# Holding the transpositions of x of the last eight chunks for the routing stage

## The chip, the core and the metric

The kernel runs on one core of a Trainium2 chip. The metric is the device time of one execution in microseconds (us). Five engines work side by side: TensorE (matmuls, in the rows PE, with its weight loads as PEld), VectorE (DVE), ScalarE (ACT), GpSimd (POOL) and SyncE (SP), which issues most of the DMA transfers. Each runs its own list of instructions in order; semaphores make one wait for another. [...]

## What is computed

Three layers, one behind the other, on 2 sequences of 768 tokens:

```python
attn = linear_attention(q, k, v, lam)          # 8 heads of 64, with decay lam
x = attn.transpose(0, 2, 1, 3).reshape(2, 768, 512)
logits = x @ w_gate                             # 8 experts
gate = sigmoid(x @ w_local)
# token s takes its best expert if s == 0 or gate < 0.5, else the expert of token s - 1
y[s] = softmax(logits[s])[e] * (relu(x[s] @ w1[e]) @ w2[e])
# last layer, with y_prev = y one token back
out = sigmoid(mix(y, y_prev, mu_r) @ w_r) * (relu(mix(y, y_prev, mu_k) @ w_k) ** 2 @ w_v)
```

## The kernel before, in words

**The attention loop** goes over 12 chunks of 128 tokens (`NT` = 12, six a sequence). For chunk t TensorE does, in this order (lines 998 to 1008): `scores(t + 1)` (L943), `update(t)` of the state (L956), `within_chunk(t)` (L967), `from_state(t)` (L977), then for the chunk before it `x_logits(t - 1)` (L985) and `x_transposes(t - 1)` (L992). The last chunk of a sequence has no update, its first no state. The attention output of a chunk comes out in bank `psO` with its 512 features on the partitions (128 x 4 x 128). ScalarE copies it to one of two buffers `xT` (`xT_copy`, L472). The router's logits are four matmuls with `xT` as weights; the four transpositions of `xT` into bank `psX` turn x back to rows of tokens, ScalarE copies these to `keep` (`keep_copy`, L476), and a DMA on ScalarE's own queue stores them in `x_dram` (`store_x`, L480).

VectorE does in a chunk: the scores times the decay (`AT`, two halves, L667), the decayed old state (`dstate`, L678), the new state (L690), the scaled q (`qsT`, L673) and the copy of the logits (L697). GpSimd makes the decayed k (`kdec`, L394). Beside that the loop prepares the first expert's weights: each of eight raw chunks is copied to a high half by ScalarE (`first_high`, `wh`, L468, queued behind keep's copy), and GpSimd takes the difference as the low half (`first_low`, `wl`, L401). SP loads q, k, v, these raw chunks, and, as each low half is done, the raw chunks of the second expert.

**The routing stage** follows, lines 1009 to 1032 on TensorE and 717 to 785 on VectorE. When the logits of chunk 11 are there, VectorE makes `code` (L731), TensorE transposes it (L1015), VectorE scans along it (`runT`, L735), TensorE turns it back (L1017), VectorE makes `onehot` and `upto`, TensorE counts (L1022 to L1025), VectorE makes the rows and columns of the slots, GpSimd `slot_col` (L420, in two halves), and TensorE multiplies these to the slots (L1031, into bank `psS0`). With the slots, GpSimd fetches the tokens' rows of x from `x_dram` by an indirect DMA (L425), for which all stores must have landed (`x_stored`). Between these matmuls, `keep_warm(n)` (L928, L931) makes n transpositions of the identity, whose result nobody reads: 10 ahead of `code`, 8 behind `run`, 12 behind the counts, 30 ahead of the first expert unit.

**Then** come the experts' units (256 tokens each) with x and weights split in high and low halves, three matmuls for a product, and the last layer by blocks of 384 tokens.

Of the kernel before, what the change touches and what calls it, by code (L numbers as in the profile page):

```python
# [26 lines left out]
ACT = mybir.ActivationFunctionType  # L27
# [7 lines left out]
P = 128  # L35


def mixer_kernel(nc, qk, kv, lam2, w_gl, w1, w2, mu, w_k, w_v, w_r, out):
# [3 lines left out]
    E = w1.shape[0]  # L42
    F = w1.shape[2]
    NC = S // P
    NT = B * NC
    N = B * S
    KD, KF = D // P, F // P
# [4 lines left out]
    BLOCKS = N // HB  # L52
    KK = 4
    UNROLL = 4
    PAIR = 2 * P
    UNITS_MAX = N // PAIR + E
    CH_LATE = 2
# [6 lines left out]
    with ctx:  # L64
# [54 lines left out]
        qk_sb, kv_sb = a_bufs[0:RING], a_bufs[RING:2 * RING]  # L119
        qsT, state, xT, kdec, AT = (a_bufs[2 * RING + 2 * i:2 * RING + 2 * i + 2] for i in range(5))  # L120
        dstate, decay = a_bufs[-2:]

# [70 lines left out]
        psH = [psQ, psK, psS0, psS1]  # L195
        psY = [psO, psU]
        psT = [psX, psL]


        names = ("lam_in powers_done decay_in ident_done zeros_done wg_in"  # L200
# [22 lines left out]
        def by(ap, n):  # L223

            return ap.rearrange("p (a b) -> p a b", a=n)
# [24 lines left out]
        def early_chunk(k):  # L250
            return (k % 2) * KD + k // 2

        def raw_done(c):
            return s["raw_in" if c < CH - CH_LATE else "raw_late"]
# [19 lines left out]
        @block.sync  # L274
        def _(sp):
            def load_qk(t):
                sp.dma_start(qk_sb[t % RING].rearrange("p a b c -> p (a b c)"), qk[t]).then_inc(qk_in[t % RING], 16)

            def load_kv(t):
                sp.dma_start(kv_sb[t % RING].rearrange("p a b -> p (a b)"), kv[t]).then_inc(kv_in[t % RING], 16)  # L280

            def load_w1(e, c, done):

                sp.dma_start(raw[:, bass.ds(c, 1), :], w1[bass.ds(e, 1), bass.ds(c * P, P), :].rearrange("o p n -> p o n")).then_inc(done, 16)

            def load_w2(e, c, done):

                sp.dma_start(raw[:, bass.ds(c + KD, 1), :].rearrange("p c (o n) -> p (c o) n", n=D),
                             w2[bass.ds(e, 1), bass.ds(c * 2 * P, 2 * P), :].rearrange("e (o p) n -> p (e o) n", p=P)).then_inc(done, 16)

            for x in o_out:
                sp.sem_inc(x, 16 * FIRST)
            for t in range(2):
                load_qk(t)
                load_kv(t)
            decay_rows(sp, 0)
            for t in range(2, RING):
                load_qk(t)
                load_kv(t)

            def load_first(k):
                (load_w2 if k % 2 else load_w1)(0, k // 2, raw0_in[k])

            load_first(0)
            load_first(1)
            for t in range(RING, NT):
                sp.wait_ge(s["scores_ps"], 2 * (t - RING) + 2)
                if t - RING > 0:
                    sp.wait_ge(s["qs_done"], FIRST + nth_update(t - RING) - (not has_state(t - RING)))
                load_qk(t)  # L310
                sp.wait_ge(s["o_ps"], t - RING + 1)
                sp.wait_ge(s["kdec_done"], nth_update(t - RING) + hands_on(t - RING))
                load_kv(t)
                if t - 2 < CH:
                    load_first(t - 2)
            for k in range(CH):
                sp.wait_ge(s["first_l"], k + 1)
                (load_w2 if k % 2 else load_w1)(1, k // 2, raw_done(early_chunk(k)))

            def raw_free(r, c):  # L320

                sp.wait_ge(s["part_l"], PARTS + r * CH + c + 1)

            with sp.Fori(0, E - 2) as r:
                for c in range(CH):
                    raw_free(r, c)
                    if c < KD:
                        load_w1(r + 2, c, raw_done(c))
                    else:
                        load_w2(r + 2, c - KD, raw_done(c))  # L330
            sp.wait_ge(s["x_stored"], 16 * NT)
            sp.dma_start(wr_raw.rearrange("p c (o n) -> p (c o) n", n=D), w_r.rearrange("(c p) n -> p c n", p=P)).then_inc(s["wr_in"], 16)

            for c in range(CH):
                raw_free(E - 2, c)
                if c < KD:
                    sp.dma_start(raw[:, c, :], w_k[c * P:(c + 1) * P, :]).then_inc(raw_done(c), 16)
                else:
                    sp.dma_start(by(raw[:, c, :], 2), w_v[(c - KD) * 2 * P:(c - KD + 1) * 2 * P, :].rearrange("(o p) n -> p o n", p=P)).then_inc(raw_done(c), 16)

            total = all_units(sp)
            for a in range(2):
                sp.wait_ge(y_out[a], total * 16 + 16)
            sp.wait_ge(s["x_ps_done"], total * 2 + 2)
            for n in range(NT):
                if n == WR_TILE:
                    sp.wait_ge(s["wrl_done"], 2)
                sp.dma_start(keep[:, n, :], y_dram[n * P:(n + 1) * P, :]).then_inc(y_in[n], 16)

            out_rows = out.rearrange("b s d -> (b s) d")  # L350
            with sp.Fori(0, BLOCKS) as blk:
                for t in range(3):
                    sp.wait_ge(s["o_done"], FIRST + blk * 3 + t + 1)
                    sp.dma_start(out_rows[bass.ds(blk * HB + t * P, P), :], o_sb[t]).then_inc(o_out[t], 16)
            for i in range(3):
                sp.wait_ge(o_out[i], 16 * FIRST + 16 * BLOCKS)
# [100 lines left out]
        def _(act):  # L457
# [11 lines left out]

            def xT_copy(t):  # L470
                act.wait_ge(s["o_ps"], t + 1)
                act.activation(xT[t % 2], by(psO[:, :], HP), ACT.Copy).then_inc(s["xT_done"], 1)  # L472

            def keep_copy(t):
                act.wait_ge(s["x_ps"], t + 1)
                act.activation(keep[:, t, :], psX[:, :], ACT.Copy).then_inc(s["keep_done"], 1)  # L476

            def store_x(t):
                act.wait_ge(s["keep_done"], FIRST + t + 1)
                act.dma_start(x_dram[t * P:(t + 1) * P, :], keep[:, t, :]).then_inc(s["x_stored"], 16)  # L480

            for t in range(NT):
                xT_copy(t)
                if t > 0:
                    keep_copy(t - 1)
                if t - 2 in range(CH):
                    first_high(t - 2)
                if t > 0:
                    store_x(t - 1)
            keep_copy(NT - 1)  # L490
            store_x(NT - 1)

            act.wait_ge(s["exp_in"], 1)
            act.activation(expd[:, :, :], shifted[:, :, :], ACT.Exp).then_inc(s["exp_done"], 1)
# [429 lines left out]
        def _(pe):  # L924
# [3 lines left out]
            def keep_warm(n, spare=psL):  # L928

                for _ in range(n):  # L930
                    pe.transpose(spare[:, 0:P], ident[:, :], ident[:, :])  # L931
# [49 lines left out]
            def x_logits(t):  # L981
                pe.wait_ge(s["xT_done"], t + 1)
                pe.wait_ge(s["logits_done"], FIRST + t)
                for a in range(KD):
                    mm = pe.matmul(psL[:, 0:E + 1], lhsT=xT[t % 2][:, a, :], rhs=wg_sb[:, a, :], start=(a == 0), stop=(a == KD - 1))  # L985
                mm.then_inc(s["logits_ps"], 1)

            def x_transposes(t):
                if t >= 1:
                    pe.wait_ge(s["keep_done"], FIRST + t)  # L990
                for a in range(KD):
                    mm = pe.transpose(psX[:, a * P:(a + 1) * P], xT[t % 2][:, a, :], ident[:, :])  # L992
                mm.then_inc(s["x_ps"], 1)

            scores(0)
# [2 lines left out]
            for t in range(NT):  # L998
                if t + 1 < NT:
                    scores(t + 1)  # L1000
                if hands_on(t):
                    update(t)
                within_chunk(t)
                if has_state(t):
                    from_state(t)
                if t > 0:
                    x_logits(t - 1)
                    x_transposes(t - 1)
            x_logits(NT - 1)
            x_transposes(NT - 1)  # L1010

            pe.wait_ge(s["keep_done"], FIRST + NT)
            keep_warm(10, psO)
            pe.wait_ge(s["code_done"], 1)
            pe.transpose(psX[0:NT, 0:P], code[:, :], ident[:, :]).then_inc(s["code_ps"], 1)  # L1015
            pe.wait_ge(s["run_done"], 1)
            pe.transpose(psL[:, 0:NT], runT[:, :], ident[0:NT, 0:NT]).then_inc(s["run_ps"], 1)  # L1017
            pe.matmul(psU[:, 0:NT], lhsT=runT[:, P - 1:P].to_broadcast([NT, P]), rhs=ident[0:NT, 0:NT],
                      start=True, stop=True).then_inc(s["run_ps"], 1)
            keep_warm(8, psO)  # L1020
            pe.wait_ge(s["onehot_done"], 1)
            pe.matmul(psQ[:, 0:E * NT], lhsT=later[:, :], rhs=onehot[:, :], start=True, stop=False)  # L1022
            pe.wait_ge(s["upto_done"], 1)
            pe.matmul(psQ[:, 0:E * NT], lhsT=ones[:, :], rhs=upto[:, :], start=False, stop=True).then_inc(s["place_ps"], 1)
            pe.matmul(psK[:, 0:E], lhsT=ones[:, :], rhs=upto[:, NT - 1:E * NT:NT], start=True, stop=True).then_inc(s["place_ps"], 1)  # L1025
            keep_warm(12, psO)
            for n in range(NT):
                if n % NC == 0:
                    pe.wait_ge(s["slot_row_done"], n // NC + 1)
# [186 lines left out]
```

## Time and profile before

| | |
|---|---|
| runs | 473.73 us median of 3 (473.35 to 474.17) |
| span of the profiled execution, first to last instruction | 471.9 us; no other time of it is given |
| TensorE busy | 443.7 us, 94% of the span |
| VectorE, ScalarE, GpSimd busy | 263.5, 193.6 and 94.7 us |
| DMA | 70.88 MB, 150 GB/s in the mean |
| attention loop | from about 13 to 76 us |
| routing stage | from about 76 to 94 us |
| first expert unit's first matmul | 97.61 us |

A time in a row is counted from the first instruction. "x4" is the number of instructions merged in a row. `[0.32 <-PE bank L943]` says that the engine sat idle for 0.32 us before, and what released it. A weight load overlaps the matmul before it. Matmul ends are modelled.

### The profile page before, as it was taken

The numbers are of one execution on the slowest core, as the hardware profiler recorded it, in microseconds if no ns is written. First come the engines' busy times: TensorE is split into PE (matmuls) and PEld (weight loads), VectorE is DVE, ScalarE is ACT, GpSimd is POOL, SyncE is SP. The second block draws the span as 40 slices with busy tenths as digits, with TensorE's granted clock in tenths as the row PEclk, the third lists the DMA queues.
The fourth block names the chain that finished last, engine by engine and source line by source line (L and its number), as shares of the span: only waits on it lengthen the run. The fifth ranks groups of instructions, "written<-read, shape, count | busy, mean of one in ns | idle before, by whom it ended". The sixth has DMA issues, their size and how long they took to land.

```text
span 471.9 us, 8162 instructions
## 1 busy us (share of the span) xinstructions
PE 443.7 (94%) x2895; PEld 399.7 (85%) x2896; DVE 263.5 (56%) x421; ACT 193.6 (41%) x306; POOL 94.7 (20%) x102
## 2 busy tenths in 40 slices
PE   6799998579999999999999992899999999999997
PEld 6798897578989898989898981798899889889985
DVE  2776895673747474748383835885154454615401
ACT  1134332063636363635353532786245344624400
POOL 2535760421414141414141410000000000000000
PEclk9899999799999999999999997899999999999999
DMA  6999973153565756565658404400100010010001
GB/s 214 408 401 341 344 303 113 45 174 142 187 264 174 281 188 267 186 258 186 259 189 344 156 22 144 146 1 0 46 24 0 22 44 0 0 44 22 1 22 44
DMA packets 28476, 70.88 MB, mean 150 GB/s; under 512 B 3170, under 2 KB 4194, under 8 KB 28452
## 3 DMA queue, kind: packets, MB, share of 16 engines
q1 hardware_dynamic: 22946, 57.95, 33.8%
q0 software_dynamic: 2816, 9.18, 5.2%
q10 hardware_dynamic: 2690, 3.44, 2.0%
q8 instruction: 15, 0.25, 0.2%
q14 instruction: 9, 0.07, 0.1%
HBM read 59.79 MB, written 10.76 MB: 150 GB/s over the span
## 4 chain that ended last, share of the span: by engine, by line
PE 90%; DMA 4%; DVE 2%; issue 1%; POOL 1%; SPq 1%; ACT 0%; DVEq 0%; POOLq 0%; ACTq 0%
PE bank L1038 24%; PE bank L1040 24%; PE bank L1039 24%; PE bank L967 3%; PE bank L943 2%; PE bank L956 2%; PE bank L977 2%; PE bank L985 2%; PE bank L1049 2%; PE bank L931 2%; DMA keep<-y_dram 1%; PE bank L992 1%; DMA decay<-powers_dram 1%; POOL slot_col L420 1%; DMA powers_dram<-pw 1%
## 5 line engine op out<-in xcount | busy, mean ns | idle before, releaser
L1038 PE MATMUL bank<-xh,wh 128*128 128x256 f32 x256 | 72.6, 284 | 2.4 <-DVE xl L790 2.4
L806 DVE TENSOR_TENSOR wl<-raw,wh 128x1024 fp32r<-128x1024 f32 x64 | 73.4, 1219 | 1.6 <-ACT wh L508 1.6
L1040 PE MATMUL bank<-xh,wl 128*128 128x256 f32 x256 | 72.6, 283 | 0.0
L1039 PE MATMUL bank<-xl,wh 128*128 128x256 f32 x256 | 72.6, 283 | 0.0
L508 ACT ACTIVATE wh<-raw 128x1024 fp32r<-128x1024 f32 x64 | 61.7, 1052 | 1.5 <-issue 1.4
L1038 PEld LDWEIGHTS bank<-xh,wh 128*128 128x128 f32 x256 | 49.2, 192 | 3.0 <-DVE xl L790 2.7
L1038 PE MATMUL bank<-wh,hh 128*128 128x512 f32 x128 | 50.7, 396 | 0.0
L1039 PE MATMUL bank<-wl,hh 128*128 128x512 f32 x128 | 50.0, 391 | 0.0
L1040 PE MATMUL bank<-wh,hl 128*128 128x512 f32 x128 | 50.0, 390 | 0.0
L1039 PEld LDWEIGHTS bank<-xl,wh 128*128 128x128 f32 x256 | 49.2, 192 | 0.3
L1040 PEld LDWEIGHTS bank<-xh,wl 128*128 128x128 f32 x256 | 49.2, 192 | 0.0
L801 DVE COPY y_sb<-bank 128x512 f32<-128x512 f32 x16 | 11.1, 692 | 65.9 <-PE bank L1040 65.9
L1038 PE MATMUL bank<-xkh,wh 128*128 128x384 f32 x128 | 43.1, 337 | 1.1 <-DVE xkl L868 1.1
L1040 PE MATMUL bank<-xkh,wl 128*128 128x384 f32 x128 | 42.9, 335 | 0.0
L1039 PE MATMUL bank<-xkl,wh 128*128 128x384 f32 x128 | 42.9, 335 | 0.0
L451 POOL DMA_INDIRECT y_dram<-y_sb,y_slots x16 | 16.9, 1058 | 127.1 <-DVE y_sb L801 127.1
L504 ACT ACTIVATE hh<-bank 128x512 fp32r<-128x512 f32 x32 | 19.1, 597 | 53.2 <-PE bank L1040 52.4
L1038 PE MATMUL bank<-wh,kkh 128*128 128x512 f32 x96 | 37.4, 390 | 0.0
L1039 PE MATMUL bank<-wl,kkh 128*128 128x512 f32 x96 | 37.4, 390 | 0.0
L1040 PE MATMUL bank<-wh,kkl 128*128 128x512 f32 x96 | 37.4, 390 | 0.0
L876 DVE TENSOR_TENSOR kk<-kk 128x384 f32<-128x384 f32 x32 | 17.7, 558 | 31.2 <-ACT kk L584 31.2
L499 ACT ACTIVATE xh<-bank 128x512 fp32r<-128x512 f32 x18 | 9.8, 595 | 59.1 <-PE bank L1049 59.1
(161 smaller groups left out, 842.9 us busy)
## 6 DMA issues: line engine op xcount, KB each, us to landing
raw<-in_w_dram SPq DMA_DIRECT2D x64, 512.0 KB, 6.3
qk_sb<-in_qk_dram SPq DMA_DIRECT2D x12, 512.0 KB, 6.7
kv_sb<-in_kv_dram SPq DMA_DIRECT2D x12, 512.0 KB, 5.6
x_dram<-keep ACTq DMA_DIRECT2D x12, 256.0 KB, 5.8
keep<-y_dram SPq DMA_DIRECT2D x12, 256.0 KB, 5.8
out_dram<-o_sb SPq DMA_DIRECT2D x12, 256.0 KB, 2.0
raw<-in_w_k_dram SPq DMA_DIRECT2D x4, 512.0 KB, 10.0
raw<-in_w_v_dram SPq DMA_DIRECT2D x4, 512.0 KB, 7.5
```

The costliest lines, as they stand in the source:

```text
L451: pool.indirect_dma_start(out=y_dram[:, :], out_offset=bass.IndirectOffsetOnAxis(ap=y_slots[:, a:a + 1], axis=0), in_=y_sb[a], in_offset=N ...
L499: act.activation(xh[:, :, a * P:(a + 1) * P], by(psT[a][:, :], KD), ACT.Copy).then_inc(s["xh_done"], 1)
L504: act.activation(hh[:, 2 * f:2 * f + 2, :], by(psH[f][:, :], 2), ACT.Relu).then_inc(s["hh_done"], 1)
L508: act.activation(parts[1 - p][0][:, c, :], raw[:, c, :], ACT.Copy).then_inc(s["part_h"], 1)
L801: dve.tensor_copy(y_sb[a], psY[a][:, :]).then_inc(s["y_done"], 1)
L806: dve.tensor_tensor(parts[1 - p][1][:, c, :], raw[:, c, :], parts[1 - p][0][:, c, :].bitcast(F32), ALU.subtract).then_inc(s["part_l"], 1)
L876: dve.tensor_tensor(kk[f % KK], kk[f % KK], kk[f % KK], ALU.mult).then_inc(s["kk_done"], 1)
L931: pe.transpose(spare[:, 0:P], ident[:, :], ident[:, :])
L967: mm = pe.matmul(psO[DH * a:DH * (a + 1), pair * P:(pair + 1) * P], lhsT=kv_sb[t % RING][:, 1, h * DH:(h + 1) * DH], rhs=AT[t % 2][:, a, p ...
L1038: pe.matmul(ps, lhsT=a_high, rhs=b_high, start=start, stop=False)
L1039: pe.matmul(ps, lhsT=a_high, rhs=b_low, start=False, stop=False)
L1040: return pe.matmul(ps, lhsT=a_low, rhs=b_high, start=False, stop=stop)
```

## The change

The eight chunks 4 to 11 (`HELD = 8`) are transposed in the routing stage. Their `xT` copies go to `keep[:, t, :]`, where they can stay; their rows are transposed to three banks in turn (`psO`, `psS1`, `psS0`), copied by ScalarE to the `kv_sb` buffers, which are free by then, and stored by SP, behind the loads of the second expert, in place of ScalarE's queue. In the loop ScalarE then has no `keep_copy` and no `store_x` for these chunks; it makes all eight copies behind its last `xT_copy`. On TensorE the held groups of four transpositions stand where keep-warm transpositions stood: three ahead of `code`, one between `code` and `run`, two behind `run`, two behind the counts with four keep-warm ones. From the fourth on, each waits for the copy that frees its bank. The wait for all copies stands ahead of the slots matmuls.

```diff
+    HELD = 8
...
+        def xT_of(t):
+
+            return xT[t % 2] if t < NT - HELD else keep[:, t, :].rearrange("p (a b) -> p a b", a=HP)
+
+        def x_rows(t):
+
+            j = t - (NT - HELD)
+            return keep[:, t, :] if j < 0 else kv_sb[j // 2][:, j % 2, :]
...
+        def x_bank(t):
+
+            return psX if t < NT - HELD else (psO, psS1, psS0)[(t - (NT - HELD)) % 3]
...
                 (load_w2 if k % 2 else load_w1)(1, k // 2, raw_done(early_chunk(k)))
+            for t in range(NT - HELD, NT):
+                sp.wait_ge(s["keep_done"], FIRST + t + 1)
+                sp.dma_start(x_dram[t * P:(t + 1) * P, :], x_rows(t)).then_inc(s["x_stored"], 16)
...
-                act.activation(xT[t % 2], by(psO[:, :], HP), ACT.Copy).then_inc(s["xT_done"], 1)
+                act.activation(xT_of(t), by(psO[:, :], HP), ACT.Copy).then_inc(s["xT_done"], 1)
...
-                act.activation(keep[:, t, :], psX[:, :], ACT.Copy).then_inc(s["keep_done"], 1)
+                act.activation(x_rows(t), x_bank(t)[:, :], ACT.Copy).then_inc(s["keep_done"], 1)
...
             for t in range(NT):
                 xT_copy(t)
-                if t > 0:
+                if t - 1 in range(NT - HELD):
                     keep_copy(t - 1)
                 if t - 2 in range(CH):
                     first_high(t - 2)
-                if t > 0:
+                if t - 1 in range(NT - HELD):
                     store_x(t - 1)
-            keep_copy(NT - 1)
-            store_x(NT - 1)
+            for t in range(NT - HELD, NT):
+                keep_copy(t)
...
             def x_transposes(t):
-                if t >= 1:
+                if 1 <= t < NT - HELD:
                     pe.wait_ge(s["keep_done"], FIRST + t)
+                if t >= NT - HELD + 3:
+                    pe.wait_ge(s["keep_done"], FIRST + t - 2)
                 for a in range(KD):
-                    mm = pe.transpose(psX[:, a * P:(a + 1) * P], xT[t % 2][:, a, :], ident[:, :])
+                    mm = pe.transpose(x_bank(t)[:, a * P:(a + 1) * P], xT_of(t)[:, a, :], ident[:, :])
                 mm.then_inc(s["x_ps"], 1)
...
                     x_logits(t - 1)
+                if t - 1 in range(NT - HELD):
                     x_transposes(t - 1)
             x_logits(NT - 1)
-            x_transposes(NT - 1)
-
-            pe.wait_ge(s["keep_done"], FIRST + NT)
-            keep_warm(10, psO)
+
+            held = iter(range(NT - HELD, NT))
+
+            def held_transposes(n):
+                for _ in range(n):
+                    x_transposes(next(held))
+
+            held_transposes(3)
             pe.wait_ge(s["code_done"], 1)
+            pe.wait_ge(s["keep_done"], FIRST + NT - HELD)
             pe.transpose(psX[0:NT, 0:P], code[:, :], ident[:, :]).then_inc(s["code_ps"], 1)
+            held_transposes(1)
             pe.wait_ge(s["run_done"], 1)
...
-            keep_warm(8, psO)
+            held_transposes(2)
             pe.wait_ge(s["onehot_done"], 1)
...
-            keep_warm(12, psO)
+            held_transposes(2)
+            keep_warm(4, psX)
+            pe.wait_ge(s["keep_done"], FIRST + NT)
             for n in range(NT):
```

## Rows read from the trace of the kernel before

**Rows 1.** Busy time of each engine by stretches, with granted clock, DMA share and GB/s.

```profile
24.00:36.00 12.00, 12.00 (x134) 10.72 (x131) 8.94 (x15) 4.18 (x7) 3.82 (x2) 1.00 1.03 402
...
60.00:72.00 12.00, 12.00 (x131) 10.68 (x132) 11.08 (x17) 4.53 (x7) 6.64 (x4) 1.00 0.74 276
```

**Rows 2.** The chain that ended last, in the attention loop: start, length, what.

```profile
54.99 1.09 PE bank L943 x16
...
59.28 0.80 PE bank L985 x8
60.08 0.49 PE bank L992 x4
60.56 1.09 PE bank L943 x16
```

**Rows 3.** The same chain, from the loop into the routing stage.

```profile
76.01 0.50 PE bank L992 x4
76.53 0.61 ACT keep L476
77.18 1.31 PE bank L931 x10
```

**Rows 4.** Timeline of TensorE's weight loads.

```profile
61.59 0.97 PEld L956 LDWEIGHTS bank<-kv_sb,kdec 128*128 128x128 f32 x8
62.67 0.85 PEld L967 LDWEIGHTS bank<-AT,kv_sb 128*64 128x64 f32 x16
...
64.59 0.97 PEld L985 LDWEIGHTS bank<-wg_sb,xT 128*128 128x128 f32 x8
...
66.07 0.97 PEld L943 LDWEIGHTS bank<-qk_sb 64*128 64x128 f32 x16 [0.17 <-issue]
...
74.94 0.97 PEld L985 LDWEIGHTS bank<-wg_sb,xT 128*128 128x128 f32 x8
```

**Rows 5.** Timeline of ScalarE in the loop and at its end.

```profile
59.32 0.60 ACT L472 ACTIVATE xT<-bank 128x512 f32<-128x512 f32 x1 [2.75 <-PE bank L977]
...
61.10 1.05 ACT L468 ACTIVATE wh<-raw 128x1024 fp32r<-128x1024 f32 x1
...
73.87 0.60 ACT L472 ACTIVATE xT<-bank 128x512 f32<-128x512 f32 x1 [1.51 <-PE bank L977]
```

**Rows 6.** Timelines of VectorE and GpSimd in the loop.

```profile
25.84 0.68 DVE L678 TENSOR_TENSOR dstate<-state,pw 128x512 f32<-128x512 f32 x1
...
46.39 2.35 POOL L401 TENSOR_TENSOR wl<-raw,wh 128x1024 fp32r<-128x1024 f32 x1 [1.11 <-ACT wh L468]
...
47.94 1.35 DVE L673 TENSOR_TENSOR qsT<-qk_sb,pw 128x512 f32<-128x512 f32 x1
...
61.69 1.29 DVE L667 TENSOR_TENSOR AT<-bank,decay 128x512 f32<-128x512 f32 x2 [0.32 <-PE bank L943]
62.22 2.35 POOL L401 TENSOR_TENSOR wl<-raw,wh 128x1024 fp32r<-128x1024 f32 x1 [1.75 <-ACT wh L468]
62.89 2.23 DVE L678 TENSOR_TENSOR dstate<-state,pw 128x512 f32<-128x512 f32 x1
```

**Rows 7.** Timeline of the routing stage, VectorE and TensorE.

```profile
77.59 0.17 DVE L731 TENSOR_TENSOR code<-code,fresh 128x12 f32<-128x12 f32 x1
...
78.22 0.09 PEld L1015 LDWEIGHTS bank<-ident,code 128*12 128x12 f32 x1
...
79.10 0.13 PEld L1017 LDWEIGHTS bank<-ident,runT 12*128 12x128 f32 x1 [0.79 <-DVE runT L735]
...
85.29 0.41 PE L1031 MATMUL bank<-slot_col,slot_row 128*128 128x96 f16 x6 [2.77 <-POOL slot_col L420]
```

**Rows 8.** The twelve stores of L480 from issue to landing, and the fetch's issue.

```profile
DMA to landing us min/median/max: 2.0/5.8/7.1
...
89.64 1.07 POOL L425 DMA_INDIRECT x_tok<-x_dram,slots  x1 [2.01 <-DVE slots L762]
```

**Rows 9.** Stretch ahead of the experts; the columns of rows 1.

```profile
87.00:88.00 1.00, 0.22 (x4) 0.25 (x5) 0.00 (x0) 0.00 (x0) 0.63 (x1) 0.50 0.00 0
```

More of the change, by code:

```diff
@@ L471, in xT_copy @@
                 act.wait_ge(s["o_ps"], t + 1)
-                act.activation(xT[t % 2], by(psO[:, :], HP), ACT.Copy).then_inc(s["xT_done"], 1)
+                act.activation(xT_of(t), by(psO[:, :], HP), ACT.Copy).then_inc(s["xT_done"], 1)
             def keep_copy(t):
                 act.wait_ge(s["x_ps"], t + 1)
-                act.activation(keep[:, t, :], psX[:, :], ACT.Copy).then_inc(s["keep_done"], 1)
+                act.activation(x_rows(t), x_bank(t)[:, :], ACT.Copy).then_inc(s["keep_done"], 1)
             def store_x(t):
                 act.wait_ge(s["keep_done"], FIRST + t + 1)
-                act.dma_start(x_dram[t * P:(t + 1) * P, :], keep[:, t, :]).then_inc(s["x_stored"], 16)
+                act.dma_start(x_dram[t * P:(t + 1) * P, :], x_rows(t)).then_inc(s["x_stored"], 16)
             for t in range(NT):
                 xT_copy(t)
-                if t > 0:
+                if t - 1 in range(NT - HELD):
                     keep_copy(t - 1)
@@ L984, in x_logits @@
                 for a in range(KD):
-                    mm = pe.matmul(psL[:, 0:E + 1], lhsT=xT[t % 2][:, a, :], rhs=wg_sb[:, a, :], start=(a == 0), stop=(a == KD - 1))
+                    mm = pe.matmul(psL[:, 0:E + 1], lhsT=xT_of(t)[:, a, :], rhs=wg_sb[:, a, :], start=(a == 0), stop=(a == KD - 1))
                 mm.then_inc(s["logits_ps"], 1)
             def x_transposes(t):
-                if t >= 1:
+                if 1 <= t < NT - HELD:
                     pe.wait_ge(s["keep_done"], FIRST + t)
+                if t >= NT - HELD + 3:
+                    pe.wait_ge(s["keep_done"], FIRST + t - 2)
                 for a in range(KD):
-                    mm = pe.transpose(psX[:, a * P:(a + 1) * P], xT[t % 2][:, a, :], ident[:, :])
+                    mm = pe.transpose(x_bank(t)[:, a * P:(a + 1) * P], xT_of(t)[:, a, :], ident[:, :])
                 mm.then_inc(s["x_ps"], 1)
```

## Prediction

> **What bounds the kernel now.** I read the table of stretches first [rows 1]: in the four stretches from 24 to 72 us TensorE is busy all the time at a granted clock of 1.00, while VectorE reaches 11.08 of 12 us only in the last one. A modelled end can make TensorE look busier than it is, so the chain of waits comes second [rows 2]. There it is to be seen that the attention loop is a chain of TensorE groups alone, one behind the other without a wait: scores, update, within the chunk, from the state, logits, x transpositions (0.49 us), and 60.56 - 54.99 = 5.57 us from scores to scores. So a group of TensorE that leaves the loop shortens it, unless another engine is nearly as long. After the loop the chain changes [rows 3]: the last four transpositions, ScalarE's copy of them, ten keep-warm transpositions, and only then the transposition of code; from there it runs through VectorE and GpSimd, and TensorE's keep-warm groups fill the time between. The timelines by engine [rows 4 to 7] give the slack.
>
> **The transpositions that leave the loop.** Eight chunks are held, 4 to 11. The groups of chunks 4 to 10 stand in the loop, seven of four transpositions each; that of chunk 11 already stands behind the logits that the routing waits for, and belongs to the next stage. A group's price has two ends. In the weight loads [rows 4] logits start at 64.59 and are done at 64.59 + 0.97 = 65.56; the next scores start at 66.07, behind the transpositions. If scores follow the logits at once, 66.07 - 65.56 = 0.51 us is saved. If they keep the 0.17 us for which TensorE now pauses ahead of scores, it is 0.34. The nearest row for a change of the tile's shape with no transposition between is update to within the chunk: 62.67 - (61.59 + 0.97) = 0.11 us of pause. I take that: 0.40 us. Six groups give 2.4 us. Behind chunk 10's group stand the last logits, which will wait for the last copy of xT: it ends at 73.87 + 0.60 = 74.47 [rows 5], so I let them start at 74.53 in place of 74.94 [rows 4], 0.41 us. **The loop gives 2.8 us**, between 7 x 0.34 = 2.4 and 7 x 0.51 = 3.6.
>
> **What hides the other engines there.** VectorE waits only 0.32 us for scores in a chunk [rows 6], so with 0.40 us less of TensorE it would become the bound, if nothing else moved. But its longest instruction, the 2.23 us of dstate, is a wait in disguise: it took 0.68 us at 25.84, with GpSimd idle. At 62.89 GpSimd was in the low half of a weight chunk (62.22 + 2.35 = 64.57), and dstate ended at 65.12, 0.55 us behind it. The same shows at qsT, 1.35 us from 47.94 on, with another phase: the low half ended at 46.39 + 2.35 = 48.74, qsT at 49.29, again 0.55 us later [rows 6]. So the end of the low half decides when dstate ends. The low half follows ScalarE's high half, at 61.10, and that stands behind keep's copy in ScalarE's queue. With the copies of held chunks gone it follows xT's copy, which ends at 59.32 + 0.60 = 59.92 [rows 5]: 1.18 us earlier. Against scores, which themselves come 0.40 us earlier, the low half gains 0.78 us, dstate ends about as much earlier, and VectorE has slack again: cost nothing. The Trainium skill, SBUF — State Buffer, section Who interferes with whom, says that a VectorE instruction with two SBUF inputs and a GpSimd one that reads SBUF exclude each other, and that the second to start is blocked until the first is done. By that rule, the trace agrees: both ends lie 0.55 us behind. By the opposite reading, two streams that share a rate, dstate would stay near 2.23 us; that is a rival below, at 471.0 us.
>
> Other edits in the loop: GpSimd's kdec comes right behind the low half and moves forward with it, so nothing. The stores of the held chunks leave the loop and ScalarE's queue; transfers take 1.03 of the DMA engines early in the loop [rows 1], but the chain waits for no load, so nothing is booked. The copies of xT of the held chunks go to keep in place of the two xT buffers: the same size, so the same time.
>
> **The routing stage.** Now code is ready at 77.59 + 0.17 = 77.76, but its transposition loads at 78.22 [rows 7], because TensorE first waits for the last keep copy and does ten keep-warm transpositions. The new order puts three held groups directly behind the logits, with no wait for a copy: 3 x 0.49 = 1.47 us from 76.01 [rows 3] on, to 77.48, ahead of code's 77.76. Then code loads at about 77.81: **0.41 us gained**; the other end is nothing, if the held groups take as long as the ten. One held group (0.49) stands between code and run; these are 79.10 - 78.22 = 0.88 us apart now [rows 7], so it fits. Two groups (eight transpositions) take the place of eight keep-warm ones, and two more with four keep-warm ones that of twelve: the same count of the same kind. From the fourth held group on each waits for the copy two chunks back; a copy takes 0.60 us as all of ScalarE's copies of that size [rows 5], and the groups are spread over some 5 us, so ScalarE keeps up. The eight copies, 4.8 us, end about 6.5 us after the logits; the slots matmuls, which wait for the last one, start 85.29 - 76.01 = 9.3 us after them. ScalarE's Exp now stands behind the copies; its result is used only after the plan is made, later still, so nothing.
>
> **The stores,** eight on SP's queue. Ahead of them stand the second expert's loads, issued within the loop; behind them loads that wait for the experts' stage. Neither waits longer. The last store is issued some 7 us after the logits. GpSimd's fetch of the rows starts at 89.64 [rows 8], 13.6 us after them, 13.2 with code's gain. So a landing of 6.2 us is covered; the stores of now took 2.0 to 7.1, 5.8 at the median, most of them beside the loop's loads [rows 8]. Cost nothing; with the worst landing 0.9 us.
>
> **Sum:** 2.8 + 0.4 = 3.2 us. The span of 471.9 us becomes 468.7. The profiled execution has no time of its own besides its span; the median of the runs, 473.73, is 1.83 us above that span, so I forecast **470.5 us**. The own range of this case: gains of 2.4 + 0 to 3.6 + 0.4, and the 0.4 us by which the runs differ, about 469.4 to 471.6.
>
> **Rivals.**
> 1. VectorE becomes the bound: dstate keeps its 2.23 us wherever the low half stands. For it: 11.08 of 12 us busy. Against it: the two ends 0.55 us behind. Then chunks 7 to 10 give 0.32 less a hand-over of about 0.05 in place of 0.40 each, a loss of 4 x 0.13 = 0.5: gain 2.7, **471.0 us**.
> 2. The held groups lengthen the routing chain: a copy is later than I think, and code, run or the one-hot matmul waits behind a held group in TensorE's order. Three places, each late by half a group to a whole one: the gain of 0.4 turns to a loss of up to 1.1, net 1.7: **472.0 us**. Against it: 0.28 us of room before code and 0.39 before run.
> 3. Slower: the last store lands late, and the fetch, with it the first expert unit, waits for it. It decides once a landing takes over 6.2 us, and the whole is slower from 6.2 + 3.2 = 9.4 on. At 11 us: **475.3 us**. For it: eight stores in a row are 2.1 MB. Against it: at the 402 GB/s of [rows 1] that is some 5 us, begun 1.5 us after the logits, so done before the last copy has been stored for long.
> 4. The change does not do what it says: TensorE's groups only look back to back and something unnamed sets the loop's pace, or the gain is lost in the low-clock stretch before the experts, where the granted clock is 0.50 [rows 9]. If the clock came back 3 us later, the experts' matmuls would lose up to half of that, 1.5 us; with half the loop's gain the net is about 0: **473.7 us**.
>
> **How the numbers follow.** Forecast 0.74, rival 1 0.08, rival 2 0.07, rival 3 0.05, rival 4 0.06. A measurement of this kernel tells about 0.2% (0.95 us) from no change. Faster by more: the forecast, rival 1 and most of rival 2, 0.88; within: rival 4 and a little of rival 2, 0.07; slower: rival 3, 0.05. The range takes the forecast's own, rival 1 and rival 2: 469.4 to 472.1.
>
> **What would show it.** In the profile after: in the chain, logits followed by scores with no transposition between from chunk 5 on, and 5.17 us from scores to scores where 5.57 stands; dstate near 1.5 us or less there; code's transposition within 0.1 us of code's end; no wait of the slots matmuls for ScalarE and none of the fetch for the stores. The prediction is wrong if a wait for VectorE stands in the loop's chain, if a keep copy stands in the routing stage's, or if the loop ends less than 2 us earlier.

## The result, and the profile after

The changed kernel takes **471.0 us** in the median of 20 runs (468.8 to 473.0), beside 473.81 us before in as many runs. The ratio is 0.9915, with a 95% interval of 0.9893 to 0.9937: 3.0 to 5.1 us less. The forecast was 470.5 us, 469.4 to 472.1, faster. The profiled execution has a span of 469.6 us beside 471.9.

The chain of the changed kernel, start, length, what (scores are L960 now, logits L1002, transpositions L1011, code's L1040; a bank is one of the pieces of the memory that TensorE's results go to):

```profile
40.37 1.09 PE bank L960 x16
...
53.71 1.09 PE bank L960 x16
...
58.00 0.80 PE bank L1002 x8
58.80 1.09 PE bank L960 x16
...
71.14 0.81 PE bank L1002 x8
71.97 0.18 DVE logits L714
...
72.28 1.03 PE bank L1002 x8
73.31 2.27 PE bank L1011 x12
75.58 0.21 PE bank L1040
75.80 0.85 PE bank L1011 x4
...
85.44 0.65 PE bank L1059 x6
```

Against [rows 2] the transpositions between logits and scores are gone, and it is 58.80 - 53.71 = 5.09 us from scores to scores in place of 5.57. Against [rows 3] the keep copy is gone from the chain, but a new piece has come ahead of the last logits: VectorE's copy of the logits before them, for which TensorE pauses. And twelve transpositions take 2.27 us, where three groups of 0.49 were expected. Three more places of the same chain before, the scores of chunk 6, the last logits and the second half of the slots matmuls:

```profile
40.24 1.09 PE bank L943 x16
...
75.11 0.89 PE bank L985 x8
...
87.78 0.64 PE bank L1031 x6
```

Timelines of the changed kernel, VectorE with GpSimd, and TensorE's weight loads at the loop's end with code:

```profile
59.66 2.36 POOL L418 TENSOR_TENSOR wl<-raw,wh 128x1024 fp32r<-128x1024 f32 x1 [1.26 <-ACT wh L485]
59.92 1.29 DVE L684 TENSOR_TENSOR AT<-bank,decay 128x512 f32<-128x512 f32 x2 [0.63 <-PE bank L960]
61.12 1.44 DVE L695 TENSOR_TENSOR dstate<-state,pw 128x512 f32<-128x512 f32 x1
...
70.86 0.97 PEld L1002 LDWEIGHTS bank<-wg_sb,keep 128*128 128x128 f32 x8
72.25 0.97 PEld L1002 LDWEIGHTS bank<-wg_sb,keep 128*128 128x128 f32 x8 [0.41 <-ACT keep L489]
...
74.90 0.17 DVE L748 TENSOR_TENSOR code<-code,fresh 128x12 f32<-128x12 f32 x1
75.17 0.14 PEld L1040 LDWEIGHTS bank<-ident,code 128*12 128x12 f32 x1
```

Where [rows 6] have dstate at 2.23 us and 0.32 us of VectorE waiting for scores, there is 1.44 and 0.63. Dstate ends at 62.56, 0.54 us behind the low half (62.02), as before. Code loads 0.10 us behind its end (75.07) in place of 0.46 [rows 7]. What released the last logits the two views name differently, ScalarE's copy of xT here and VectorE's copy in the chain; the run with another bank, below, decides it.

The stretches at the start of the routing stage (the third number from the end is the granted clock):

```profile
73.00:74.00 1.00, 1.00 (x9) 1.00 (x9) 0.55 (x6) 0.09 (x1) 0.00 (x0) 0.80 0.06 16
74.00:75.00 1.00, 1.00 (x7) 1.00 (x6) 0.90 (x6) 0.74 (x2) 0.00 (x0) 0.50 0.00 0
...
76.00:77.00 1.00, 1.00 (x7) 0.67 (x5) 0.24 (x1) 0.53 (x2) 0.00 (x0) 0.50 0.78 283
77.00:78.00 1.00, 1.00 (x10) 0.98 (x9) 0.65 (x4) 0.44 (x2) 0.00 (x0) 1.00 0.70 262
```

So TensorE ran at 0.50, its 1.2 GHz level, from about 73.6 to 77 us, which it did not in the profile before. The stores, from issue to landing:

```profile
DMA to landing us min/median/max: 2.0/2.0/2.2
```

**Where the time went**, by the two profiles. From the scores of chunk 6 (40.24 before, 40.37 after) to the last logits (75.11 and 72.28) it is 34.87 and 31.91 us: **2.96 us gained in the loop**. From the last logits to the second half of the slots matmuls (87.78 and 85.44) it is 12.67 and 13.16: **0.49 us lost**, code's gain included. From there to the first expert matmul (97.61 and 95.44) 9.83 and 10.00: 0.17 lost; the chain waits there for the fetched rows to land, where before it ran through the 30 keep-warm transpositions. With 0.13 us by which the loop began later, 2.96 - 0.49 - 0.17 - 0.13 = 2.17 us at the first expert matmul, of the 2.3 us between the spans.

### The profile page after: what moved, and what is told of

It is laid out like the page before. It is cut to its first block, busy times and chain, and to the rows that moved or that the text cites. A ratio compares the mean times of both kernels' runs of the same rounds, so it can differ in the third digit from the quotient of the medians.

```text
span 469.6 us, 8111 instructions
## 1 busy us (share of the span) xinstructions
PE 442.8 (94%) x2869; PEld 399.9 (85%) x2870; DVE 259.6 (55%) x421; ACT 193.3 (41%) x306; POOL 94.4 (20%) x102
## 4 chain that ended last, share of the span: by engine, by line
PE 90%; DMA 4%; DVE 2%; issue 1%; POOL 1%; SPq 0%; ACT 0%; POOLq 0%; DVEq 0%
PE bank L1066 25%; PE bank L1068 24%; PE bank L1067 24%; PE bank L984 3%; PE bank L960 3%; PE bank L973 2%; PE bank L994 2%; PE bank L1002 2%; PE bank L1077 2%; PE bank L1136 1%; DMA keep<-y_dram 1%; PE bank L1011 1%; DMA decay<-powers_dram 1%; DMA x_tok<-x_dram,slots 1%; POOL slot_col L437 1%
```

## The experiments

My theory was: TensorE is the bound of the loop, so each group gives 0.48 us; VectorE stays covered only because GpSimd's low half moves forward; the last group gives nothing, because the last logits now wait for VectorE; code's order gives 0.4 us, and the half clock takes it back. The ratios are against the kernel before, in runs on the same chip as each; it took 474.26 us in the median on the chip of the other bank, the late high half, code's order and four held, 475.37 on that of the two kernels with filled gaps, and 476.97 on that of the rest. So across chips the ratios are to be compared, and not the medians.

| kernel | us | ratio, 95% interval |
|---|---|---|
| changed, again | 471.77 | 0.9911, 0.9875 to 0.9947 |
| last logits in another bank | 470.31 | 0.9898, 0.9857 to 0.9938 |
| a group in the pause | 471.09 | 0.9897, 0.9858 to 0.9936 |
| high half late | 473.22 | 0.9966, 0.9937 to 0.9995 |
| code order alone | 473.59 | 0.9972, 0.9943 to 1.0002 |
| four held | 474.16 | 0.9992, 0.9964 to 1.0019 |
| twelve held | 469.82 | 0.9869, 0.9827 to 0.9912 |
| twelve held, other bank | 469.75 | 0.9864, 0.9818 to 0.9910 |
| gaps filled | 473.56 | 0.9967, 0.9940 to 0.9994 |
| twelve held, other bank, gaps filled | 469.49 | 0.9876, 0.9835 to 0.9918 |

The intervals are as wide as most of the effects looked for, so below the rows of the profiles carry the verdicts, and the times only where they are far enough apart.

**The cover of VectorE.** The high halves of the weights go back behind the scores:

```diff
                 if t - 2 in range(CH):
+                    if t > NT - HELD:
+                        act.wait_ge(s["scores_ps"], 2 * (t + 2) + 1)
                     first_high(t - 2)
```

> The changed kernel, but from chunk 5 on ScalarE's high half of the weights waits for the scores of the next chunk, so that it and GpSimd's low half stand about where they stood before the change, against scores. Theory (dstate is blocked until GpSimd's low half is done, so the earlier low half is the cover of VectorE): dstate is 2.2 us again instead of 1.44, VectorE becomes the bound, 5.25 to 5.3 us from scores to scores instead of 5.09, in three or four chunks, so 0.6 to 0.8 us more than the changed kernel, about 471.7. Rival (VectorE has slack wherever the low half stands): 5.09 us and 471.0.

Its timelines of VectorE and GpSimd:

```profile
51.91 2.35 POOL L418 TENSOR_TENSOR wl<-raw,wh 128x1024 fp32r<-128x1024 f32 x1 [0.43 <-ACT wh L485]
51.99 2.83 DVE L697 TENSOR_TENSOR dstate<-state,pw 128x512 f32<-128x512 f32 x1
54.23 1.50 POOL L411 TENSOR_TENSOR kdec<-kv_sb,decay 128x512 f32<-128x512 f32 x1
...
68.07 2.36 POOL L418 TENSOR_TENSOR wl<-raw,wh 128x1024 fp32r<-128x1024 f32 x1 [1.31 <-ACT wh L485]
68.78 2.20 DVE L697 TENSOR_TENSOR dstate<-state,pw 128x512 f32<-128x512 f32 x1
```

A wait of TensorE between 44 and 76 us (total, times, longest):

```profile
PEld bank L975 <- POOL kdec L411: 1.3, 3, 1.0
```

And its chain:

```profile
47.66 2.35 POOL wl L418
50.01 1.48 POOL kdec L411
...
67.67 1.19 DVE AT L686 x2
68.86 2.13 DVE dstate L697
```

The same dstate takes 2.83 and 2.20 us, in both cases 0.55 us past the end of the low half (54.26 to 54.82, 70.43 to 70.98). The Trainium skill, SBUF — State Buffer, section Who interferes with whom, says that a VectorE instruction with two SBUF inputs contends with a GpSimd instruction that reads SBUF, and that the later of the two is blocked; the trace agrees here at a third and fourth phase. GpSimd and VectorE are both in the chain now, the loop from the scores of chunk 6 to the last logits is 74.95 - 41.41 = 33.54 us, 1.63 more than the changed kernel's 31.91, and the time 473.22. I had expected 0.6 to 0.8 us, and VectorE's part, at the end of the loop, is 0.73 (from the scores at 65.82 to the last logits 9.13 us, in the changed kernel 72.28 - 63.88 = 8.40). I had not seen that kdec, behind the low half in GpSimd's queue, would hold the update too (1.0 us at the worst). But the edit overshoots: the low half starts 2.26 us behind the scores (62.94 and 60.68), where it stood at 62.22 - 60.56 = 1.66 before the change and stands at 59.66 - 58.80 = 0.86 after it. So the run shows that the place of the low half decides whether VectorE is covered, and that one too late costs over half of the loop's gain; what it would cost at its old place is not shown.

**The last logits.** They go to a bank that is free:

```diff
-                pe.wait_ge(s["logits_done"], FIRST + t)
+                if t < NT - 1:
+                    pe.wait_ge(s["logits_done"], FIRST + t)
...
+            return psL if t < NT - 1 else psX
```

> The changed kernel, but the last chunk's logits go to bank psX, which is free then, so that they need not wait for VectorE's copy of the logits before them out of psL. Theory (the last logits now wait for that copy, 1.39 us from one logits group to the next, and this ate the gain of the seventh group): the distance falls to 1.0 us, the routing stage begins 0.35 to 0.4 us earlier, about 470.6 us against 471.0. Rival (ScalarE's last copy of xT holds them as long): the distance stays at 1.35 to 1.39 and the time at 471.0.

In its weight loads both logits groups are one piece without a pause:

```profile
70.71 1.99 PEld L1007 LDWEIGHTS bank<-wg_sb,keep 128*128 128x128 f32 x16
72.54 1.38 PEld L1016 LDWEIGHTS bank<-ident,keep 128*128 128x128 f32 x12
```

From the scores of chunk 6 (40.22) to code (74.38) it is 34.16 us, in the changed kernel 74.90 - 40.37 = 34.53: 0.37 us, as expected. The copy out of psL was what held them, and not ScalarE's copy of xT. The twelve transpositions load in 1.38 us in place of 2.13, at full clock. The median, 470.31, is a ratio of 0.9898 beside 0.9915; their intervals overlap.

**A group in the pause** instead:

```diff
+            pe.wait_ge(s["xT_done"], NT)
+            held_transposes(1)
             x_logits(NT - 1)
+            held_transposes(2)
```

> The changed kernel, but the first held group stands between the last two logits groups, where TensorE now pauses for VectorE, and two held groups behind them. Theory (the pause goes before a stretch at half the clock at the start of the routing stage): the last logits start 0.1 us later, no half clock there in the profile, and the time is level with or up to 0.5 us under the changed kernel's. Rival (the clock there has nothing to do with the pause): as the changed kernel or 0.1 us more, half the clock as often.

Its chain, then its weight loads, with code's at the end:

```profile
71.11 0.80 PE bank L1002 x8
71.90 0.55 PE bank L1011 x4
72.45 0.85 PE bank L1002 x8
```

```profile
70.83 0.97 PEld L1002 LDWEIGHTS bank<-wg_sb,keep 128*128 128x128 f32 x8
...
72.22 0.97 PEld L1002 LDWEIGHTS bank<-wg_sb,keep 128*128 128x128 f32 x8
...
75.09 0.09 PEld L1042 LDWEIGHTS bank<-ident,code 128*12 128x12 f32 x1 [1.13 <-DVE code L748]
```

In its chain and loads the last logits begin 72.22 - 70.83 = 1.39 us after the ones before, just as with the pause, so the group is free there. No half clock follows: the granted clock is 1.00 until 83.6 us. The time, 471.09, does not tell it from the changed kernel.

**The changed kernel once more:**

> The changed kernel itself, beside the others on the same chip. Theory (loop 2.9 us shorter, code 0.36 us earlier, and a stretch at half the granted clock at the start of the routing stage in a part of the executions, behind the pause ahead of the last logits): about 471.0 us, 5.09 us from scores to scores, and where the profile shows no half clock between the last logits and the counts, that part is 0.7 us shorter than in the first profile. Rival (that stretch belongs to this kernel in every execution): half the clock there again.

```profile
73.35 0.18 DVE logits L714
...
73.66 1.03 PE bank L1002 x8
74.69 2.01 PE bank L1011 x12
```

The half clock stands there again (2.01 us for twelve transpositions): the rival's point. Over all profiles, it is there in four of the six with the pause (the changed kernel twice, the late high half, the filled gaps) and in none of the six without (before, code order, other bank, group in the pause, twelve with other bank, with and without filled gaps). So the two go together, but not always; that the pause causes it is not shown. An idle TensorE alone does not bring it here: with the group in the pause its weight loads stand still for 1.13 us ahead of code's transposition, against 0.41 us in the changed kernel's pause, and the clock stays at 1.00. What it costs is: from the last logits to the second half of the slots matmuls the four-held and twelve-held kernels, which have the pause but no half clock behind it, take 86.49 - 74.19 = 12.30 and 83.78 - 71.48 = 12.30 us, the changed kernel 85.44 - 72.28 = 13.16 and 86.63 - 73.66 = 12.97: 0.7 to 0.9 us. Before, it was 87.78 - 75.11 = 12.67, so code's order is worth 0.37 when the clock is full.

**Code's order alone**, on the kernel before:

```diff
-            pe.wait_ge(s["keep_done"], FIRST + NT)
             keep_warm(10, psO)
             pe.wait_ge(s["code_done"], 1)
+            pe.wait_ge(s["keep_done"], FIRST + NT)
```

> The kernel before, with one edit: the wait for the last keep copy stands behind the ten keep-warm transpositions and the wait for code, not ahead of them. Nothing is held. Theory (code's transposition was 0.4 us late because of that wait): code loads within 0.1 us of its end, the span is 0.4 us shorter, 473.4 us. Rival (what is gained there is lost in the next waits): 473.8.

```profile
79.38 0.17 DVE L731 TENSOR_TENSOR code<-code,fresh 128x12 f32<-128x12 f32 x1
79.60 0.09 PEld L1015 LDWEIGHTS bank<-ident,code 128*12 128x12 f32 x1 [0.47 <-DVE code L731]
```

Code loads 0.05 us behind its end, as expected. From the last logits to the second half of the slots matmuls it takes 89.06 - 76.89 = 12.17 us, 0.50 less than before, so the gain is not lost in the next waits, as the rival has it. The ratio, 0.9972 with 1.0002 inside its interval, allows the 0.4 us and cannot show it.

**How many groups.** Four held, with `HELD = 4` and keep-warm transpositions where the other held groups stood:

> The changed kernel with four chunks held (8 to 11) in place of eight; three held groups ahead of code, one ahead of run, then keep-warm transpositions as before the change. Theory (each group that leaves the loop gives 0.48 us, the last of them, chunk 10's, nothing, and code's earlier transposition 0.36): two groups, 0.96 + 0.36 = 1.3 us less than before, about 472.5 us. Rival A (the gain comes from the routing stage's order, not from the groups): about as the changed kernel, 471.0. Rival B (the loop's gain comes with a phase that eight chunks set up): 473.4.

The loop from the scores of chunk 6 is 74.19 - 40.38 = 33.81 us, 1.06 less than before: two groups at 0.48 and nothing, or nearly so, for chunk 10's. So rival B is out by the rows: the loop gains with four chunks as well. The time, 474.16, shows no gain. Its ratio, 0.9992 (0.9964 to 1.0019), leaves out rival A, which needs 0.994, but holds the theory's 1.3 us (0.9973) as well as none: the time cannot show the theory. In this profile the clock is at 0.50 once more, at 97 to 100 us, in the first expert unit; its routing stage (12.30) is the undisturbed one.

Twelve held, with the last four chunks' rows in qk buffers and six groups behind the counts:

```diff
-    HELD = 8
+    HELD = 12
...
+            if j >= 8:
+                return qk_sb[j // 2 - 2].rearrange("p a b c -> p a (b c)")[:, j % 2, :]
...
-            held_transposes(2)
-            keep_warm(4, psX)
+            held_transposes(6)
```

> The changed kernel with all twelve chunks held: the rows of the last four go to qk buffers that are free by then, six held groups behind the counts in place of two and four keep-warm transpositions. Theory (each group that leaves the loop gives 0.48 us as long as TensorE is the bound; the routing stage has 2.8 us of TensorE and 2 us of ScalarE to spare ahead of the slots): four more groups, 1.9 us less than the changed kernel, about 469.1 us. Rival A (the first chunks wait for their loads anyway): 0.5 us less or nothing. Rival B (twelve copies of 0.6 us make the slots wait for ScalarE): 470 to 471.

```profile
24.37 1.09 PE bank L962 x16
...
28.66 0.80 PE bank L1004 x8
29.46 1.09 PE bank L962 x16
```

Its chain has 5.09 us from scores to scores from chunk 3 on (the scores ahead of that run in part at half the clock): from the scores of chunk 3 to those of chunk 6 it takes 39.63 - 24.37 = 15.26 us, before 40.24 - 23.52 = 16.72, so 0.49 for each of three groups; neither the loads nor ScalarE's twelve copies stand in the chain. The median is 469.82, 1.95 us under the changed kernel on the same chip (471.77), as expected, though the two intervals overlap. With the other bank as well:

> All twelve chunks held, and the last logits in bank psX without a wait for the copy of the logits before them. Theory (the two gains add up): 1.9 + 0.4 us less than the changed kernel, about 468.7 us. Rival (once the start of the routing stage moves forward, the copies and the slots' wait for them decide): no better than the twelve alone.

469.75 us: the second gain does not show in the time. In the rows it is there, 72.97 - 38.87 = 34.10 us from the scores of chunk 6 to code beside 74.10 - 39.63 = 34.47 in the plain twelve. But in its profile the first expert unit runs at half the clock from its first matmul at 92.36 until 97.7 us, in that of the plain twelve only from 95.1 to 98.5.

**The gaps before the slots filled**, on the changed kernel (`keep_warm(24, psX)` for 4, `keep_warm(14, psX)` between the halves, 40 for 30):

> The changed kernel with TensorE's idle time before the slots filled: 24 keep-warm transpositions behind the counts instead of 4, 14 between the two halves of the slots matmuls, 40 instead of 30 ahead of the first expert unit. Nothing else. Theory (the clock falls because TensorE idles between the counts and the slots, and the low stretch lands on other work in some executions): the granted clock stays at 1.00 from the counts to the fetch's landing, no matmul of the first expert unit at half clock, 0.5 to 1 us less than the changed kernel, about 470.5 us. Rival (the low stretch lies under the fetch of the rows and costs nothing): as the changed kernel, within 0.3 us.

Stretches of this kernel, columns as above, then its first expert matmuls in its chain:

```profile
90.00:92.00 2.00, 1.70 (x15) 1.29 (x13) 0.99 (x4) 0.00 (x0) 0.31 (x1) 1.00 0.67 219
...
94.00:96.00 2.00, 0.00 (x0) 0.00 (x0) 0.69 (x1) 0.85 (x2) 0.99 (x2) 0.74 0.00 0
96.00:98.00 2.00, 1.89 (x9) 1.89 (x10) 1.46 (x2) 2.00 (x3) 1.80 (x2) 0.50 0.62 160
98.00:100.00 2.00, 2.00 (x11) 2.00 (x11) 2.00 (x3) 2.00 (x3) 0.00 (x0) 0.50 0.71 203
```

```profile
96.69 0.22 PE bank L1069
96.91 0.21 PE bank L1070
```

My theory of the gaps fell. From the counts to the fetch the clock does stay full, but it then falls in the wait ahead of the first unit, which no filling of mine covers, and lies on the experts' own matmuls (one each 0.21 us in place of 0.12). Before, it lay on keep-warm transpositions under the fetch [rows 9], where it cost little: they ended at 94.28 us, and the second fetch, issued at 91.02, took 3.4 us to land. By its ratio the kernel is slower than the changed one by some 0.5%, 2.5 us: 0.9967 (0.9940 to 0.9994) against 0.9915 (up to 0.9937), though the changed kernel's second runs, 0.9911 (up to 0.9947), overlap with it. That the filling moved the low clock there is not shown: the other bank (93.7 to 97 us), code's order (98.7 to 102 us), four held and both twelve held have it on the first unit's matmuls as well, with nothing filled.

> Twelve chunks held, the last logits in bank psX, and the idle time filled likewise (8 behind the counts, 14 between the halves, 40 ahead of the first unit). Theory (the parts add up): loop and routing as in the kernel with twelve held, and no half clock in the first unit, where that kernel's profile had one; 0.5 to 1.5 us less than it, about 468.5 us. Rival (the clock falls later all the same, in the wait between the first unit's transpositions and its matmuls): as that kernel, 469.7.

The rival's point: 0.50 from 92 to 98 us in its first unit, and 469.49 us, a ratio of 0.9876, level with the twelve held (0.9869). The three with twelve held are the furthest ahead by their ratios, and the plain one is the simplest of them; no interval of theirs is clear of the changed kernel's.

## Why the prediction was right, and where its steps were off

**The loop.** TensorE as its bound was right, and the sum nearly so: 2.8 us booked, 2.96 measured. That it came so near is in part luck: two terms were off and nearly cancel. A group gave 0.48 to 0.49 us, not 0.40: behind the logits the scores keep none of the pause that I took from the update's row, and the upper end, 0.51, was the better one. And the seventh group gave next to nothing (2.96 us less six times 0.48 leaves 0.08), where I had 0.41: I looked for ScalarE's copy of xT as the next wait of the last logits, and overlooked that they also wait for VectorE to take the logits before them out of the same bank. Before, the transpositions of chunk 10 lay in this wait. The other bank shows it. By the letter one of the prediction's own signs of being wrong stands there, a wait for VectorE in the chain of the loop; it is this one wait, ahead of the last logits, and between the chunks the chain has none.

**VectorE's cover** was right in its mechanism and its size: dstate 1.44 us, near 1.5 as written, and still 0.55 us behind the low half. Rival 1 is out. That the cover hangs on the low half is shown by the late high half; its 1.6 us, kdec's wait included, belong to a low half later than it stood before the change, so the price of a lost cover, 0.5 us in rival 1, was not measured.

**The routing stage.** Code's 0.41 us was there, 0.36 to 0.37, and 0.50 with its order alone. The held groups did not delay what follows at full clock, so rival 2's mechanism is out. But its place was hit in another way: with the half clock behind the new pause, three groups take 2.27 us in place of 1.47, the held group stands in the chain between code and run, and the stage loses 0.49 us net. I had looked at the clock only in the stretch before the experts.

**The stores** landed within 2.2 us, the last issued near 80.5 and the fetch at 87.31: rival 3 was far off. Rival 4 is out by the loop's 5.09 us, and its low-clock stretch before the experts took no more than 0.17 us of the gain; what it said of a low clock that eats the gain came true in another place, at the start of the routing stage.

**The sum.** 3.2 us were forecast; the two profiles show 2.3, the medians 2.8, the ratio 4.0 (3.0 to 5.1). The steps add up to 2.96 + 0.37 = 3.3 us, less 0.7 to 0.9 where the half clock follows the pause, and the ratio's interval holds that sum without it. Two medians also leave out a tail: five of the twenty executions before took 476.2 to 479.5 us, the longest of the changed kernel 473.0. On the chips of the experiments, where the clock of the kernel before is on record, its executions of 477 to 479.2 us had a mean clock of 0.961 to 0.964, those under 476 us 0.970 to 0.978, and the changed kernel's twenty 0.966 to 0.978. How often the half clock is there, and how it falls later in either kernel's executions, the single profiles can't tell; so the difference between 2.3 and 4.0 is not settled in detail.

## What to carry to other kernels

When a piece of work leaves a busy engine, look for the wait that it covered: here the seventh of eight groups had covered a copy out of a shared bank, and putting one of the held groups back into just that place costs nothing. Before an engine is called nearly the bound by its busy time, see whether its long instructions end with another engine's: 1.55 of the 2.23 us of VectorE's longest one were a wait (with GpSimd idle it took 0.68), and it moved when the other's queue did. And when a kernel's clock falls, see what lies under the low stretch before filling gaps: under keep-warm transpositions it cost little, on expert matmuls each took 0.21 us in place of 0.12, and the kernel with filled gaps was by its ratio slower than the one without.

## What the runs showed of the hardware that I had not expected

The clock's low stretches do not stay with one part of the kernel: they stood under keep-warm work before (0.50 at 87 us), there and at the start of the routing stage after (73.6 to 77 us), and in the first expert unit in seven of the twelve profiles, the two with filled gaps among them (95 to 101.6 us in the first of these). Every profile has two more, outside of what was changed: near 15 us, with 3.4 us at 0.50 before and after and 6.8 in the second profile of the changed kernel, and near 290 us, with 10.3, 13.7 and 10.2 us. So two profiles of one kernel can differ by more than an edit is worth: the last logits of the changed kernel begin at 72.28 us in the first and at 73.66 in the second. At 0.50 a group of four transpositions took 0.85 us in place of 0.49, and an expert matmul followed the other after 0.21 in place of 0.12 us. The mean clock of the changed kernel's executions ranges from 0.966 to 0.978, and their spans with it, from 471.2 down to 467.0 us: most of its spread goes with that.
